# A recurrent scan's state faded on VectorE in place of TensorE, and its loads paced by the scores

**Profile.** How to read it: one execution, slowest core, us unless ns; L and a number is a source line. 1 busy time by engine, 2 the same in 40 slices (tenths; PEclk the granted TensorE clock), 3 DMA queues, 4 the chain that set the end, 5 groups by cost and what they waited for, 6 DMA issues and landing times.

```text
span 716.8 us, 16281 instructions
## 1 busy us (share of the span) xinstructions
PE 669.3 (93%) x6415; PEld 641.5 (89%) x6415; DVE 450.9 (63%) x1098; ACT 203.1 (28%) x420; POOL 169.8 (24%) x185
## 2 busy tenths in 40 slices
PE   6889999745999999999999999999999999999995
PEld 5779989635899999999999999999999999999995
DVE  7736655786856876686768577756876683362230
ACT  5212224402312411331152115212411341152121
POOL 6957775403003101110111022002101131011001
PEclk9999998857999999999999999999999999999998
DMA  8987784105005001400410041005001314000000
GB/s 204 252 234 216 198 278 175 47 1 190 19 1 210 34 2 54 156 33 0 157 51 33 0 179 41 22 0 208 33 0 62 147 52 191 0 1 34 1 1 33
DMA packets 18049, 63.65 MB, mean 89 GB/s; under 512 B 3280, under 2 KB 7120, under 8 KB 15952
## 3 DMA queue, kind: packets, MB, share of 16 engines
q0 software_dynamic: 5376, 34.61, 13.1%
q1 hardware_dynamic: 9168, 23.61, 12.1%
q10 hardware_dynamic: 3456, 4.72, 1.9%
HBM read 53.49 MB, written 9.44 MB: 88 GB/s over the span
## 4 chain that ended last, share of the span: by engine, by line
PE 89%; DVE 6%; issue 2%; POOL 1%; DMA 1%; ACT 0%; POOLq 0%; SPq 0%; DVEq 0%
PE bank L1144 24%; PE bank L1146 23%; PE bank L1145 23%; PE bank L989 4%; PE bank L1013 3%; PE bank L1007 2%; PE bank L1049 1%; PE bank L1058 1%; PE bank L1108 1%; PE bank L1068 1%; PE bank L1032 1%; PE bank L1140 1%; PE bank L1036 1%; DVE above L733 1%; DVE above L728 1%
## 5 line engine op out<-in xcount | busy, mean ns | idle before, releaser
L414 POOL DMA_INDIRECT raw<-in_w,w_row x16 | 17.6, 1098 | 235.0 <-issue 129.8
L450 POOL DMA_INDIRECT out<-ot,idsc x24 | 26.8, 1115 | 190.5 <-ACT ot L585 188.0
L1144 PE MATMUL bank<-hh,w2h 128*128 128x384 f32 x192 | 66.6, 347 | 1.4 <-DVE w2l L961 1.4
L1144 PE MATMUL bank<-xh,w1h 128*128 128x384 f32 x192 | 67.8, 353 | 0.0
L1146 PE MATMUL bank<-xh,w1l 128*128 128x384 f32 x192 | 64.7, 337 | 0.0
L1146 PE MATMUL bank<-hh,w2l 128*128 128x384 f32 x192 | 64.5, 336 | 0.0
L1145 PE MATMUL bank<-xl,w1h 128*128 128x384 f32 x192 | 64.5, 336 | 0.0
L1145 PE MATMUL bank<-hl,w2h 128*128 128x384 f32 x192 | 64.4, 336 | 0.0
L894 DVE TENSOR_TENSOR hl<-tmp_c,hh 128x384 fp32r<-128x384 f32 x48 | 26.8, 558 | 56.9 <-ACT hh L570 56.9
L567 ACT ACTIVATE tmp_a<-bank 128x384 f32<-128x384 f32 x48 | 23.6, 492 | 130.2 <-PE bank L1146 130.2
L557 ACT ACTIVATE hh<-bank 128x384 fp32r<-128x384 f32 x64 | 31.5, 493 | 77.0 <-PE bank L1146 76.9
(11 more groups left out here) (182 smaller groups left out, 1714.4 us busy)
## 6 DMA issues: line engine op xcount, KB each, us to landing
rk<-in_rk SPq DMA_DIRECT2D x48, 192.0 KB, 3.7
kv<-in_kv SPq DMA_DIRECT2D x24, 384.0 KB, 5.1
x_rows<-ysb ACTq DMA_DIRECT2D x24, 192.0 KB, 3.5
given_m<-in_m SPq DMA_DIRECT2D x3, 1152.0 KB, 10.9
given_m<-in_m_out SPq DMA_DIRECT2D x1, 1152.0 KB, 16.1
out<-ot,idsc POOLq DMA_INDIRECT x24, 2.6
xg<-x_rows,idg POOLq DMA_INDIRECT x21, 3.1
raw<-in_w,w_row POOLq DMA_INDIRECT x16, 7.8
```

What stands on the lines that cost most here:

```text
L414: g.indirect_dma_start(out=raw[i][:], out_offset=None, in_=(w1_d, w2_d)[i], in_offset=bass.IndirectOffsetOnAxis(ap=w_row[:, 0:1], axis=0), ...
L450: g.indirect_dma_start(out=out_d, out_offset=bass.IndirectOffsetOnAxis(ap=idsc[:, j:j + 1], axis=0), in_=ot[:, j, :], in_offset=None, boun ...
L1144: pe.matmul(out, wh_, ah, start=first, stop=False)
```

**Timings so far.**

- time, median of 3 runs: 719.68 us (717.58 to 720.1)
- the profiled execution's own time, and its span: 718.56 us, 716.8 us
- mean granted clock of TensorE: 0.966
- TensorE busy: 669.3 us (93%)
- VectorE busy: 450.9 us (63%)
- ScalarE busy: 203.1 us (28%)
- GpSimd busy: 169.8 us (24%)
- chain that ended last: PE 89%, DVE 6%, issue 2%, POOL 1%, DMA 1%

**Task.**

```python
def _attn_ref(r, k, v, w, u):                 # (B, H, S, D) = (4, 8, 768, 48)
    state = np.zeros((B, H, D, D))
    for t in range(S):
        kt, vt, rt = (k[:, :, t], v[:, :, t], r[:, :, t])
        cur = np.einsum('bhd,bhe->bhde', u[None] * kt, vt)
        y[:, :, t] = np.einsum('bhd,bhde->bhe', rt, state + cur)
        state = w[None, :, :, None] * state + np.einsum('bhd,bhe->bhde', kt, vt)
    return y

def _moe_ref(x, w_gate, w1, w2):              # x (3072, 384), 8 experts, F = 1024
    ...                                       # greedy choice by logits, CAP = 384 tokens each
    for e in range(E):
        mask = assigned == e
        out[mask] = np.maximum(x[mask] @ w1[e], 0.0) @ w2[e]
    return out

def _moe2_ref(x, w1, w2, w3, w_out):          # G = 768
    h = np.maximum(np.maximum(x @ w1, x @ w2), x @ w3)
    return h @ w_out
```

**Patch.** The state moves to a float32 tile `state` of its own, zeroed once by GpSimd. TensorE sums the k-v products of a unit alone, with 64 weight columns a head in place of 48, so that all 128 rows of the PSUM region are written. VectorE makes `state = decay * state + products`, one instruction for each of four pairs of heads, and ScalarE copies `state` to `blocks`. The tile `fade`, its eight ScalarE instructions and the fade products go. The load of unit u waits for the scores of unit u - `AHEAD(u)`: 3 ahead up to unit 5, 4 for units 6 to 9, and so on to 8 for unit 22; the wait for the load two before stays for unit 2 alone.

```diff
+def AHEAD(u):
+    return min(Q, 3 + max(0, u - 2) // 4)
...
+        state = at("state", [ROWS, B, NP, D], F32, (place[0] + 63) // 64 * 64)
...
-        fade = sb("fade", [ROWS, NP, D])
...
-                    if u >= 2:
-                        sp.wait_ge(s_in[u - 2], 48)
+                    if u == 2:
+                        sp.wait_ge(s_in[0], 48)
                 else:
                     sp.wait_ge(s_yps, u - Q + 1)
                     sp.wait_ge(s_stps, u - Q + 1)
                     sp.wait_ge(s_dv, u - Q + 1)
+                if u >= 3:
+                    sp.wait_ge(s_scores, 2 * (u - AHEAD(u) + 1))
                 load(u)
...
+            g.memset(state[:], 0.0).then_inc(s_set, 1)
...
-                    act.wait_ge(s_stps, u + 1)
+                    act.wait_ge(s_state, u + 1)
                     act.wait_ge(s_yps, u + 1)
-                    a.copy(blocks[rows, b, :, par, :],
-                           bank[rows, 4 + 2 * (b % 2), 0:NP * D].rearrange("p (n d) -> p n d", d=D)).then_inc(s_block, 1)
+                    a.copy(blocks[rows, b, :, par, :], state[rows, b, :, :]).then_inc(s_block, 1)
...
-            for n in range(NP):
-                for par in range(2):
-                    rows_ = slice(64 * par, 64 * par + 64)
-                    a.activation(fade[rows_, n, :], ident[rows_, 64 * par:64 * par + D], ACT.Relu,
-                                 scale=powers[rows_, 7, 0, n:n + 1]).then_inc(s_fade, 1)
...
+            def update(u):
+                b = u % B
+                dve.wait_ge(s_stps, u + 1)
+                if u >= B:
+                    dve.wait_ge(s_block, 2 * (u - B) + 2)
+                for n in range(NP):
+                    ins = v.scalar_tensor_tensor(out=state[:, b, n, :], in0=state[:, b, n, :],
+                                                 scalar=powers[:, 7, 0, n:n + 1],
+                                                 in1=bank[:, 4 + 2 * (b % 2), n * D:(n + 1) * D],
+                                                 op0=ALU.mult, op1=ALU.add)
+                ins.then_inc(s_state, 1)
...
                     mask(n)
+                if 1 <= n < NU - B + 1:
+                    update(n - 1)
...
                 if u >= 2:
-                    pe.wait_ge(s_block, u * 2 - 2)
+                    pe.wait_ge(s_state, u - 1)
...
-                if not first_chunk:
-                    for h in range(H):
-                        n, par = h // 2, h % 2
-                        pe.matmul(bank[64 * par:64 * par + D, where, n * D:(n + 1) * D], fade[:, n, :],
-                                  blocks[:, b, n, par, :], start=n == 0, stop=False, skip_group_check=True)
+                flat = kv[q][:].rearrange("p two h d -> p (two h d)")
                 for h in range(H):
                     n, par = h // 2, h % 2
-                    mm = pe.matmul(bank[64 * par:64 * par + D, where, n * D:(n + 1) * D], kv[q][:, 0, h, :], kv[q][:, 1, h, :],
-                                   start=first_chunk, stop=True, skip_group_check=True)
+                    mm = pe.matmul(bank[64 * par:64 * par + 64, where, n * D:(n + 1) * D], flat[:, h * D:h * D + 64],
+                                   kv[q][:, 1, h, :], start=True, stop=True, skip_group_check=True)
```

More of the change, by code:

```diff
@@ L261, in build @@
         s_stps = sem("state_summed")
-        s_fade = sem("fade_ready")
+        s_state = sem("state_updated")
         s_uw = sem("u_times_w_ready")
@@ L296, in build @@
         s_out = sem("out_stored")
-        N_SET = 18
+        N_SET = 19
         block = ctx.enter_context(nc.Block())
@@ L511, in _ @@
                        zeros[:].unsqueeze(1).broadcast_to([ROWS, 2 * NP, P])).then_inc(s_gapq, 1)
-            act.wait_ge(s_ident, 1)
-            act.wait_ge(s_dve, 7)
-            for n in range(NP):
-                for par in range(2):
-                    rows_ = slice(64 * par, 64 * par + 64)
-                    a.activation(fade[rows_, n, :], ident[rows_, 64 * par:64 * par + D], ACT.Relu,
-                                 scale=powers[rows_, 7, 0, n:n + 1]).then_inc(s_fade, 1)
             act.wait_ge(s_tabT, 1)
@@ L1021, in grow @@
                 b, q = u % B, u % Q
-                first_chunk = u < B
                 pe.wait_ge(s_knsc, u + 1)
                 if u >= 2:
-                    pe.wait_ge(s_block, u * 2 - 2)
+                    pe.wait_ge(s_state, u - 1)
                 where = 4 + 2 * (b % 2)
-                if u == B:
-                    pe.wait_ge(s_fade, 2 * NP)
-                if not first_chunk:
-                    for h in range(H):
-                        n, par = h // 2, h % 2
-                        pe.matmul(bank[64 * par:64 * par + D, where, n * D:(n + 1) * D], fade[:, n, :],
-                                  blocks[:, b, n, par, :], start=n == 0, stop=False, skip_group_check=True)
+                flat = kv[q][:].rearrange("p two h d -> p (two h d)")
                 for h in range(H):
                     n, par = h // 2, h % 2
-                    mm = pe.matmul(bank[64 * par:64 * par + D, where, n * D:(n + 1) * D], kv[q][:, 0, h, :], kv[q][:, 1, h, :],
-                                   start=first_chunk, stop=True, skip_group_check=True)
+                    mm = pe.matmul(bank[64 * par:64 * par + 64, where, n * D:(n + 1) * D], flat[:, h * D:h * D + 64],
+                                   kv[q][:, 1, h, :], start=True, stop=True, skip_group_check=True)
                 mm.then_inc(s_stps, 1)
```

**Forecast.** TensorE was taken to bound the steady scan. From 719.7 us, 4.3 for the state and 5 for paced loads gave 710.4, plus 0.4 for late loads at the start: 710.8 us, range 705.5 to 716.5.

**Outcome.** Change in run time: -0.82%.

The kernel after takes 711.92 us (711.49 to 713.72, 4 runs) beside 719.05 us for the kernel before: a ratio of 0.9918, 95% interval 0.9898 to 0.9939, 7.1 us less. Measured again later, beside its own parts, it took 713.22 us (9 runs) against 718.53 us, ratio 0.9949 (0.9921 to 0.9977), 5.3 us less. So the gain is 5 to 7 us by the medians; the two intervals reach from 1.7 to 7.3 us.

What follows compares the result with a forecast made beforehand.

Steps and rivals of the forecast that it cites:

- the state's: Steady scan, TensorE: fade products go, k-v products get 64 columns; 0.29 us saved a unit, net 4.3 us.
- the paced loads': Scan's start, 30 to 40 us: paced loads bring back most of 5.55 us of stalls, plus low-clock cost; 5 of 7 counted.
- the room that the forecast gave them: Steady scan: VectorE's additions cost at most 1.1 us, making 4.15 in a unit of about 4.54; GpSimd's 3.64 fits too.
- The way to a slower kernel: Scan: VectorE's additions slow beside GpSimd, over 5 us a unit, and stalls only move: 723 us; slower given 0.05.
- the stall beside the load of the shared weights: Burst of shared weights at 100 us: it isn't paced, so its stall stays; no gain counted.
- The diagnosis under it: TensorE's waits of 3.32 and 2.23 us, amid gate products, were taken for late instructions behind queued loads.

**Why the prediction was right on the time and wrong on where it came from.**

The forecast was 710.8 us, and 711.92 were measured. That agreement is luck in good part. Of its two terms, the state's was 4.3 us and 6.15 were measured for the state alone; the paced loads' was 5 us and nothing was measured for them.

**The main cause is the state's decay on VectorE.** With the state moved and the loads given out as before, the kernel took 712.38 us beside 718.53: 6.15 us less, as much as both parts together brought (5.3 us in the same comparison, 7.1 in the first). With the pacing alone it took 718.81, no change. In the profiles of the kernel before and of the one with the state alone, the second is ahead by 1.2 us at unit 8, 3.7 at unit 18, 7.4 at unit 21 and 6.6 at the end.

**The term for the products had the right mechanism and nearly the right size.** The forecast said that TensorE bounds a unit, and that a unit saves 0.29 us: the fade products' 0.49 and the k-v products' 0.36, less 0.56 for k-v products with 64 weight columns. Measured: those take 0.60 us, so 0.25 are saved, and the unit went from 4.83 to 4.58 us, exactly that. Sixteen faded units give 4.0 us; the first four units lose 0.11 each (0.60 against 0.49, with 0.07 forecast); net 3.6 against 4.3 forecast. The price of the columns can be read from the starts of the product records, which come in pairs, one pair for each float32 product: at full clock a pair follows the last after 45 ns with 48 columns and after 58 or 59 with 64, so eight heads cost 0.11 us more, just the 0.60 - 0.49 measured. At clock 0.50 a pair with 64 columns follows after 107 ns. The Trainium skill, "TensorE: Matmul & The Clock Gate", section "LDWEIGHTS (loading the stationary operand)", says that a weight load's time goes with its columns, about columns / 1.2 ns. That it goes with the columns agrees. Its 53 ns for 64 columns is the distance of these rows at clock 0.50, two loads in 107 ns; at full clock two loads take 58 or 59.

**VectorE and GpSimd had the room that the forecast gave them.** Four additions were put at 1.1 us at most; they took 0.77 to 0.79 a unit from the first's start to the last's end (255 ns each, overlapping), VectorE rose from 6.29 to 8.17 of 10 us, and TensorE stayed busy for 10.00 of 10 in the steady scan. The way to a slower kernel, VectorE as the bound at over 5 us a unit, didn't come. GpSimd's time moved among its three products, and their sum rose only from 92.3 to 95.1 us over 24 units.

**The term left out: some 2 us beside the shared weights.** The forecast said that the stall beside the load of the shared weights, at 103 us, stays, and gave no gain there. In four profiles of kernels with fade products, the stretch from the scores of unit 18 to those of unit 21 took 17.85 to 19.43 us, in four without them 15.09 to 16.12. The averages are 2.81 us apart, and the products of three units are 0.75 of that. With the 3.6 us of the products, the 2.1 that remain make 5.7, against 6.15 measured for the state alone. In the kernel before, one stall of 1.60 us is followed by 7 us at half clock (scores at 2.01 us in place of 1.09); with the state alone there are two of 0.79 and 0.74 us and the clock stays full. Why the fade products matter there is argued, not shown: TensorE's instructions come in blocks of some 126 products, a unit has 127 products with fades and 111 without, so a block lasts about 4.8 us with them and 126 / 111 x 4.58 = 5.2 without, and the next block has 0.4 us longer to arrive. It fits with the last block's end that every profile passes without a stall before the shared weights come (behind product record 1851, at 92 to 100 us): in the three kernels with fades and full loads the newest instruction packet had ended only 1.8 to 1.9 us before, in the four without fades 3.6 to 4.5 us before. A kernel with fades that gives out the shared weights one per unit was to lose the stall. It didn't (1.58 us again, 720.63 us in all), so it doesn't take all four weights at once to make it. More the run can't say, since its pacing made a wait of its own: ScalarE worked on a late shared weight before it copied the state, and TensorE stood for 1.4 us up to 124.75.

**The step that failed is that paced loads bring the stalls' time back.** The forecast put 5 us on it, over half of its gain, and the pacing alone brought none (718.81 us against 718.53, ratio 0.9991 to 1.0042). The diagnosis under it was right: the stalls are instructions that come late behind loads. Between two stalls lie 125 or 126 product records or a multiple of that, and in all eight profiles each of the 26 stalls from 25 to 125 us ends 1.2 to 1.7 us after a 16 KB packet of instructions has landed. When the loads from unit 8 on were cut to an eighth, the stalls of 3.32 and 2.23 us went, TensorE was busy for 10.00 of 10 us at full clock, and unit 8 began at 46.50 us, where it began at 53.15 in the kernel before and at 48.14 to 54.86 in all seven profiles with full loads. So there was time to win, and the remedy was the error. Pacing takes no byte away. The first units run at about 4 us each, and 768 KB of load with 192 KB of store in 4 us are some 245 GB/s, which is what the transfers moved when they were full (250 GB/s, share 1.04, from 30 to 40 us). And the lead that the old rule built up by 45 us is built up later by the new one, beside units that had no stalls: from 70 to 80 us the transfers' share is 0.94 against 0.75. A gentler or a later pacing was not tried. With the pacing alone unit 8 starts 5.0 us earlier and the ten units behind it take 3.4 us longer (51.8 against 48.3), in stalls of 0.50 to 1.03 us. The 1.6 us then left in that profile are within what executions differ by: the medians are 0.3 us apart.

The Trainium skill, "Runtime: NRT & Kernel Launch", section "Instruction fetch mechanics", says that instructions stream in blocks of 16 KiB (256 instructions) and that the cost of a block's boundary is mostly hidden. The block's size agrees: the kernel before moves 37 such packets with 0.61 MB, 16 KB each, and its stalls lie a multiple of some 251 products and weight loads apart. By the second half there would have been no stalls to win or lose; here it holds while the transfers have room (none in the kernel before from 50 to 100 us, at a share of 0.76) and fails where they have none (3.32 us at a share of 1.04).

**How far the numbers carry.** The same kernel's executions differ by 5 us and more, and a part of that goes with the clock: of the 13 executions of the kernel before that were measured last, the three with a mean granted clock of 0.952 or 0.953 took 719.75 to 720.64 us and the one with the highest, 0.969, took 715.24. But others took 719.87 at 0.966 and 716.9 at 0.961. A single profile's start of the scan is therefore no evidence: unit 8 began at 53.48 us in one profile of the kernel after and at 49.12 in the other. What is called shown above rests on medians, on the steady units, or on all eight profiles; the 2 us beside the shared weights are an average over four profiles of each kind. Open stays whether the two kernels with paced weights really lie further apart (10.1 us by the medians, 8.6 by the ratios) than the two without (6.15 and 5.4): the intervals overlap. In the profiled pair 3.9 us of the distance are there at unit 8, behind a start at half clock from 20 to 40 us, and 3.0 come after unit 21, with the wait for ScalarE.

**What to carry to other kernels.**

A transfer that is delayed isn't removed: before pacing loads to relieve something else, compare the bytes that the next units need with what the queues moved when they were full, and look where the lead will be rebuilt. In a program of many short products TensorE's own instructions are a stream with a deadline, here one 16 KB block for each 125 or 126 product records; where TensorE stands for nothing that the profile shows, look for an instruction packet that has just landed. Fewer instructions for a unit help by their time, and perhaps once more by the distance between blocks, which no run here shows by itself. And test the parts of a change alone: a sum that comes out right can be made of one term that is too small and one that is nothing.

**What was not expected of the hardware.**

- An instruction block arrives late by up to 3.3 us when the transfers are full (share 1.04), and what follows can cost more than the stall: after 2.55 us of standing the granted clock was 0.50 from 35 to 45 us, and one unit took 8.35 us (35.05 to 43.40) in place of 4.58.
- A stall isn't always followed by the half clock: 1.34 us in the kernel with the state on VectorE and paced weights left the clock at 1.00 from 100 to 110 us; in the kernel before, where TensorE stood for 1.60 us, that stretch had 0.77.
- GpSimd's three products of a unit traded time among each other with the change (`kv` with `npow` from 1053 to 1708 ns, `prod` from 1350 to 1268, `dotv` from 1442 to 987), with the sum nearly kept. Why was not tested.
